# Taking 1/re from VectorE's reciprocal and one product, in place of a logarithm, an exponential and two correction steps

## What was changed

VectorE takes the reciprocal of re as soon as re is loaded, and one product with im gives the ratio. ScalarE's Ln and Exp for 1/re are gone, and so are VectorE's product of re with the inverse and the correcting step. The old correction left the ratio's sign turned; the sine's scale now takes the minus sign. Two waits are added for the loads that overwrite a unit's input. In VectorE's list the reciprocal stands mostly where the check or the first product stood, the product where the correcting step stood.

```diff
+                    sp.wait_ge(squares_done, 1)          # load_a, u == 2
+                    sp.wait_ge(squares_done, u - 1)      # load_a, later units
-            def log_re(u):            # ScalarE
-                nc.scalar.activation(unit.ratio, unit.a[:, 0, :], ACT.Ln).then_inc(log_re_done, 1)
-            def inverse_re(u):        # ScalarE
-                nc.scalar.activation(unit.ratio, unit.ratio, ACT.Exp, scale=-1.0).then_inc(inverse_re_done, 1)
...
-                nc.scalar.activation(unit.sin, unit.sin, ACT.Sin, scale=math.pi / 2).then_inc(sines_done, 1)
+                nc.scalar.activation(unit.sin, unit.sin, ACT.Sin, scale=-math.pi / 2).then_inc(sines_done, 1)
...
-            def ratio0(u):            # VectorE
-                nc.vector.tensor_tensor(unit.a[:, 1, :], unit.a[:, 1, :], unit.ratio, ALU.mult).then_inc(ratio0_done, 1)
-            def inverse_check(u):
-                nc.vector.tensor_tensor(unit.checked, unit.a[:, 0, :], unit.ratio, ALU.mult).then_inc(inverse_checked, 1)
-            def ratio_step(u):
-                nc.vector.scalar_tensor_tensor(out=unit.ratio, in0=unit.checked, scalar=2.0, in1=unit.a[:, 1, :],
-                                               op0=ALU.subtract, op1=ALU.mult).then_inc(ratio_done, 1)
+            def inverse_of_re(u):
+                if u == 0:
+                    dve.wait_ge(loaded_re, 16)
+                else:
+                    dve.wait_ge(loaded_a[u % 4], 16 * (u // 4 + 1))
+                if unit.before is not None:
+                    dve.wait_ge(atan_done, unit.before + 1)
+                nc.vector.reciprocal(unit.ratio, unit.a[:, 0, :]).then_inc(inverse_re_done, 1)
+            def ratio(u):
+                if u == 0:
+                    dve.wait_ge(loaded_a[0], 16)
+                dve.wait_ge(inverse_re_done, u + 1)
+                nc.vector.tensor_tensor(unit.ratio, unit.ratio, unit.a[:, 1, :], ALU.mult).then_inc(ratio_done, 1)
...
-            inverse_check(0)          # the start of VectorE's list
-            ratio0(0)
+            inverse_of_re(0)
             abs2(0)
             abs2(1)
-            ratio_step(0)
-            ratio0(1)
-            inverse_check(1)
-            ratio_step(1)
+            ratio(0)
+            inverse_of_re(1)
+            ratio(1)
             log_step(0)
             log_scan(0)
```

More of the change, by code:

```diff
@@ L161, in __init__ @@
                 self.log2, self.eps = self.squares[:, 0:w], self.squares[:, w:2 * w]
-                self.ratio, self.checked, self.cos, self.sin = (room[:, i * w:(i + 1) * w] for i in range(2, 6))
+                self.ratio, self.cos, self.sin = (room[:, i * w:(i + 1) * w] for i in (2, 4, 5))
                 if self.pair:
@@ L259, in gated_scan_mixer_mlp_kernel @@
         log_abs2_done = sem("log_abs2_done")
-        log_re_done = sem("log_re_done")
         inverse_re_done = sem("inverse_re_done")
@@ L264, in gated_scan_mixer_mlp_kernel @@
         log_eps_done = sem("log_eps_done")
-        ratio0_done = sem("ratio0_done")
-        inverse_checked = sem("inverse_checked")
         ratio_done = sem("ratio_done")
@@ L697, in square @@
                 nc.scalar.activation(unit.squares, unit.a.rearrange("p x c -> p (x c)"), ACT.Square).then_inc(squares_done, 1)
-            def log_re(u):
[L700 to L708, removed]
-                nc.scalar.activation(unit.ratio, unit.a[:, 0, :], ACT.Ln).then_inc(log_re_done, 1)
-            def inverse_re(u):
-                unit = Unit(u)
-                act.wait_ge(log_re_done, u + 1)
-                nc.scalar.activation(unit.ratio, unit.ratio, ACT.Exp, scale=-1.0).then_inc(inverse_re_done, 1)
             def log_abs2(u):
@@ L734, in log_eps @@
                 nc.scalar.activation(eps, eps, ACT.Ln).then_inc(log_eps_done, 1)
-            def inverse_of_re(u):
-                log_re(u)
-                inverse_re(u)
             def log_magnitude(u):
@@ L879, in slot @@
                 use_logs()
-                prepare(n + 2, square, inverse_of_re, log_magnitude)
+                prepare(n + 2, square, log_magnitude)
                 if j == ST:
@@ L929, in rest @@
                 square(3)
-                log_re(3)
-                inverse_re(3)
                 inverse_mag(2)
@@ L955, in rest @@
                 use_logs()
-                log_re(4)
                 keep_khat(3, 1)
@@ L963, in rest @@
                 keep_khat(4, 0)
-                inverse_re(4)
                 round_turns(3)
@@ L991, in rest @@
                 use_logs()
-                log_re(5)
                 round_turns(4)
                 round_piece(act, 2)
-                inverse_re(5)
                 grow_q(4)
@@ L1018, in rest @@
                 use_logs()
-                log_re(6)
                 round_piece(act, 6)
                 round_piece(act, 4)
-                inverse_re(6)
                 log_abs2(5)
@@ L1046, in rest @@
                 inverse_mag(6)
-                log_re(7)
                 round_turns(6)
@@ L1059, in rest @@
                 square(7)
-                inverse_re(7)
                 keep_khat(8, 1)
@@ L1074, in rest @@
                 use_logs()
-                log_re(8)
                 round_x(6)
@@ L1079, in rest @@
                 grow_q(7)
-                inverse_re(8)
                 shrink_k(7)
@@ L1100, in rest @@
                 use_logs()
-                log_re(9)
-                inverse_re(9)
                 round_turns(8)
@@ L1138, in rest @@
                 use_logs()
-                log_re(10)
-                inverse_re(10)
                 relu_hidden(22)
@@ L1185, in _ @@
             use_logs()
-            log_re(0)
-            inverse_re(0)
             square(0)
             square(1)
-            log_re(1)
             log_abs2(0)
-            inverse_re(1)
             inverse_mag(0)
@@ L1206, in _ @@
             decay(0)
-            log_re(2)
             square(2)
-            inverse_re(2)
             abs_of_turns(0)
@@ L1247, in abs2 @@
                 nc.vector.tensor_tensor(unit.eps, unit.log2, unit.eps, ALU.add).then_inc(abs2_done, 1)
-            def ratio0(u):
+            def inverse_of_re(u):
                 unit = Unit(u)
-                dve.wait_ge(squares_done, u + 1)
-                dve.wait_ge(inverse_re_done, u + 1)
-                nc.vector.tensor_tensor(unit.a[:, 1, :], unit.a[:, 1, :], unit.ratio, ALU.mult).then_inc(ratio0_done, 1)
-            def inverse_check(u):
-                unit = Unit(u)
-                dve.wait_ge(inverse_re_done, u + 1)
-                nc.vector.tensor_tensor(unit.checked, unit.a[:, 0, :], unit.ratio, ALU.mult).then_inc(inverse_checked, 1)
-            def ratio_step(u):
-                unit = Unit(u)
-                dve.wait_ge(ratio0_done, u + 1)
-                dve.wait_ge(inverse_checked, u + 1)
-                nc.vector.scalar_tensor_tensor(out=unit.ratio, in0=unit.checked, scalar=2.0, in1=unit.a[:, 1, :],
-                                               op0=ALU.subtract, op1=ALU.mult).then_inc(ratio_done, 1)
+                if u == 0:
[6 more added lines that the diff above has]
+            def ratio(u):
+                unit = Unit(u)
+                if u == 0:
+                    dve.wait_ge(loaded_a[0], 16)
+                dve.wait_ge(inverse_re_done, u + 1)
+                nc.vector.tensor_tensor(unit.ratio, unit.ratio, unit.a[:, 1, :], ALU.mult).then_inc(ratio_done, 1)
             def ratios(u):
-                ratio0(u)
-                inverse_check(u)
-                ratio_step(u)
+                inverse_of_re(u)
+                ratio(u)
             def log_step(u):
@@ L1554, in rest @@
                 sum_turns(2)
-                inverse_check(3)
+                inverse_of_re(3)
                 log_step(2)
@@ L1561, in rest @@
                 wrap(2)
-                ratio0(3)
                 mask(2, 0)
@@ L1566, in rest @@
                 carry_turns(2)
-                ratio_step(3)
+                ratio(3)
                 hat(4, 0)
@@ L1585, in rest @@
                 abs2(4)
-                ratio0(4)
+                inverse_of_re(4)
                 grown_qk(3)
@@ L1593, in rest @@
                 mask(5, 1)
-                inverse_check(4)
                 log_step(4)
-                ratio_step(4)
+                ratio(4)
                 hat(6, 0)
@@ L1620, in rest @@
                 add_mixed(0, 5)
-                inverse_check(5)
+                inverse_of_re(5)
                 rest_u(0, 3)
                 rest_u(0, 4)
-                ratio0(5)
                 rest_hidden(0)
@@ L1632, in rest @@
                 hat(7, 1)
-                ratio_step(5)
+                ratio(5)
                 rest_hidden(1)
@@ L1651, in rest @@
                 abs2(6)
-                ratio0(6)
+                inverse_of_re(6)
                 grown_qk(5)
@@ L1656, in rest @@
                 carry_turns(5)
-                inverse_check(6)
-                ratio_step(6)
```

(26 more changed lines are left out.)

## What the kernel has to compute

```python
# a_re is uniform in 0.85..0.95, a_im normal with 0.1
mag = np.sqrt(a_re * a_re + a_im * a_im)
scale = np.minimum(mag, 0.999) / (mag + 1e-06)
a_re_n, a_im_n = (a_re * scale, a_im * scale)
for t in range(S):
    new_re = ar * S_re - ai * S_im
    new_im = ar * S_im + ai * S_re
    S_re, S_im = (new_re + k[t] v[t]^T, new_im)
    y[:, :, t] = np.einsum('bhd,bhde->bhe', q[:, :, t], S_re)
# then token mixing, channel mixing, layer norm and a second channel MLP
```

## Where the time went without the edit

| | before |
|---|---|
| median of 3 runs | 849.91 us (847.83 to 851.72) |
| the profiled execution's own time | 848.06 us |
| its span | 846.3 us |
| TensorE (PE) busy | 805.4 us, 95% |
| VectorE (DVE) busy | 468.1 us, 55% |
| ScalarE (ACT) busy | 408.6 us, 48% |

### Profiler output for the unedited kernel

The page is one execution under the profiler, slowest core; times in us unless marked ns, Lnnn a source line. Parts: engine busy times, 40 slices in busy tenths (PEclk is TensorE's granted clock), DMA queues, the critical chain, the costliest instruction groups (busy, mean ns, idle before and its releaser), DMA issues.

```text
span 846.3 us, 16402 instructions
## 1 busy us (share of the span) xinstructions
PE 805.4 (95%) x6839; PEld 788.7 (93%) x6839; DVE 468.1 (55%) x811; ACT 408.6 (48%) x746; POOL 26.7 (3%) x39
## 2 busy tenths in 40 slices
PE   0588999999999999999999999999999999999998
PEld 0478999999999999999999999999999999999998
DVE  7999987778667868676724642543133223312122
ACT  8997878776576775677642421322112112211111
POOL 1001010100000000000000000000000000000000
PEclk9999999999999999999999999999999999999999
DMA  9657543443233334122407100000020001000000
GB/s 362 227 167 241 165 127 103 131 128 113 85 86 86 112 110 144 29 86 67 131 3 252 57 1 1 1 1 28 1 84 2 29 29 57 29 1 29 1 29 30
DMA packets 46701, 71.16 MB, mean 84 GB/s; under 512 B 5024, under 2 KB 38048, under 8 KB 46112
## 3 DMA queue, kind: packets, MB, share of 16 engines
q1 hardware_dynamic: 46624, 70.09, 26.0%
HBM read 42.86 MB, written 8.26 MB: 60 GB/s over the span
## 4 chain that ended last, share of the span: by engine, by line
PE 86%; ACT 2%; SPq 2%; DMA 1%; DVE 1%; issue 1%; ACTq 0%; DVEq 0%
PE bank L380 25%; PE bank L382 24%; PE bank L381 24%; PE bank L1887 4%; PE bank L1905 2%; PE bank L1911 2%; SPq L539 1%; PE bank L1924 1%; PE bank L1873 1%; PE bank L1984 1%; DMA v_t<-in_v_cols_dram 1%; PE bank L2057 1%; DMA rows<-hats 1%; ACT L685 0%; ACT turned_x L902 0%
## 5 line engine op out<-in xcount | busy, mean ns | idle before, releaser
L864 ACT ACTIVATE hidden<-bank 128x384 fp32r<-128x384 f32 x192 | 93.8, 490 | 340.0 <-PE bank L382 340.0
L1435 DVE SCALAR_TENSOR_TENSOR hidden<-bank,hidden 128x384 fp32r<-128x384 f32 x192 | 106.0, 553 | 270.5 <-ACT hidden L864 270.4
L380 PE MATMUL bank<-ch,hidden 128*128 128x384 f32 x576 | 192.7, 335 | 0.3
L382 PE MATMUL bank<-ch,hidden 128*128 128x384 f32 x576 | 192.7, 335 | 0.0
L381 PE MATMUL bank<-ch,hidden 128*128 128x384 f32 x576 | 192.4, 334 | 0.0
L380 PEld LDWEIGHTS bank<-ch,hidden 128*128 128x128 f32 x576 | 108.1, 188 | 1.5 <-issue 1.1
L382 PEld LDWEIGHTS bank<-ch,hidden 128*128 128x128 f32 x576 | 108.1, 188 | 0.0
L381 PEld LDWEIGHTS bank<-ch,hidden 128*128 128x128 f32 x576 | 108.1, 188 | 0.0
L380 PE MATMUL bank<-turned_x,ch 128*128 128x384 f32 x288 | 101.2, 351 | 0.3 <-DVE hidden L1435 0.3
L382 PE MATMUL bank<-turned_x,ch 128*128 128x384 f32 x288 | 96.7, 336 | 0.0
L381 PE MATMUL bank<-turned_x,ch 128*128 128x384 f32 x288 | 96.6, 336 | 0.0
(11 more groups left out here) (182 smaller groups left out, 1315.4 us busy)
## 6 DMA issues: line engine op xcount, KB each, us to landing
rows<-hats SPq DMA_DIRECT2D x120, 128.5 KB, 2.5
a_t<-in_a_rows_dram SPq DMA_DIRECT2D x18, 384.0 KB, 4.1
qk_t<-in_qk_rows_dram SPq DMA_DIRECT2D x18, 384.0 KB, 3.8
v_t<-in_v_cols_dram SPq DMA_DIRECT2D x24, 192.0 KB, 3.9
plain_ch<-in_moe_w_ch_dram SPq DMA_DIRECT2D x6, 768.0 KB, 6.1
out_dram<-x_u SPq DMA_DIRECT2D x24, 192.0 KB, 2.0
x_kept_dram<-x_u SPq DMA_DIRECT2D x18, 192.0 KB, 2.7
x_u<-x_kept_dram SPq DMA_DIRECT2D x18, 192.0 KB, 3.3
```

The costliest lines, as they stand in the source:

```text
L380: nc.tensor.matmul(ps, lhs_h, rhs_h, start=first, stop=False, skip_group_check=True)
L382: return nc.tensor.matmul(ps, lhs_l, rhs_h, start=False, stop=final, skip_group_check=True)
L864: nc.scalar.activation(hid_h[:, m % NHID, :], hid_ps[m % 2][:, 0:HALF], ACT.Relu).then_inc(hidden_rounded, 1)
L1435: nc.vector.scalar_tensor_tensor(out=hid_l[:, m % NHID, :], in0=hid_ps[m % 2][:, 0:HALF], scalar=0.0, in1=hid_h[:, m % NHID, :].bitcast(F3 ...
```

## Measured

New time over old: 1.021, so slower.

The changed kernel takes 867.95 us (median of 6 runs, 866.28 to 871.03) against 849.68 us before (6 runs): a ratio of 1.021 with a 95% interval of 1.0191 to 1.0228, so 16 to 19 us slower. The profiled execution after is one of its slower ones (869.22 us, span 867.4) and the one before one of its faster ones (848.06 us), so the two profiles lie 21.1 us apart, some 3 us more than the medians, and shifts read from the traces are to be taken so.

A forecast was written before the change was run, and what follows sets the result against it. The prediction took VectorE to bound the start and TensorE to bound from 135 us on. Reciprocals in units 0 to 4 add 16 us and later ones nothing, giving 866 us, range 847 to 878; slower 0.78.

The forecast's parts named there:

- The other side that the prediction named: Reciprocal runs as one pass, VectorE's start 3.6 us shorter, 846 us; chances: faster by over 0.5% 0.14, within 0.5% 0.08.
- The price of the reciprocal: On VectorE, a float32 division assumed to cost about seven passes: 6.4 us for a wide unit, 3.2 for a narrow one.
- the prediction's estimate of 20 us: VectorE's start, units 0 to 4: with eight passes per reciprocal, the added time would be about 20 us.
- The delay at the start: Before about 81 us, VectorE's list bounds; units 0 to 4 add 2.3 + 4.6 + 4.6 + 2.3 + 2.3 = 16 us.
- Beyond 81 us VectorE has room, and I add nothing: Units after the start: VectorE has room for 2.3 us more per unit, so nothing is added.

## Afterwards

### Why the prediction was right, and which two of its terms were wrong

The forecast was 866 us and the measured time is 867.95 us. The main cause is the one that it named: a float32 reciprocal on VectorE costs several passes, in a list that has no room for it at the start (and, which it did not foresee, not enough later). With the reciprocal alone replaced by a product of the same shape, and everything else as changed, the kernel took 848.61 us against 850.58 before; with it 867.95. The other side that the prediction named, a reciprocal that runs as one pass, was put at 3.6 us of gain; with that product the gain was 2.0 us, 0.2%, and at the start VectorE waited for ScalarE for 4.35 us, against 2.59 before.

**The price of the reciprocal was set too high.** With no row for it, the prediction assumed seven passes, 6.4 us for 768 elements and 3.2 for 384. Measured are 4.95 and 2.54 us, where a product takes 0.95 and 0.55: 5.2 and 4.6 products. By the difference of the two widths it is 6.26 ns for each element ((4947 - 2543) / 384) against 1.05 ns ((952 - 550) / 384), six to one. The Trainium skill, "VectorE: DVE Perf Modes", section "First, the fixed hardware budget", describes the operation as an iterative divide with a repeat count of 8. Taken as eight passes, as the prediction's estimate of 20 us did, that is more than the trace shows: 6.0 by the element, 5.2 for the wide unit.

**The delay at the start was therefore oversized.** That VectorE's list sets the start held: it is busy 28.66 of 30 us from 30 to 60 us, and each unit's reciprocal shows as a step in the start times of what stands behind it. But the sum for units 0 to 4 was 16 us, and the last hats of the start (VectorE's products that the matrix products of the scan need) come 9.6 us later: 3.7 us from units 0 and 1 together, 3.1 from unit 2, 1.7 and 1.1 from units 3 and 4. At the measured price the prediction's own sum gives 9.8 us: 3.05 more for each of three wide units, 1.44 for each of two narrow ones, less the 2.25 us for which VectorE had waited for ScalarE at the start. With the reciprocal in these five units alone the kernel was 10.9 us slower. A further 2.9 us came in before the first token-mixing sum, in a stretch where TensorE's granted clock was half; 2.3 of them went when the clock was held up there by filler products. They need not be the reciprocal's: with it in units 5 to 20 alone the clock was half in the same stretch and 3.15 us came in there, before the first reciprocal. That would account for the 3 us by which the two profiles lie further apart than the medians, but it is not shown, since only one execution of the kernel before has a trace.

**"Beyond 81 us VectorE has room, and I add nothing" was wrong, and it made up for the first error.** With the reciprocal in units 5 to 20 alone the kernel was 8.3 us slower, though VectorE was busy only 78.9 of 105 us before, from 135 to 240 us. The error was to take the room as an average. VectorE's instructions run in order, and TensorE waits for some of them: it is their place in the list that counts. One case, VectorE's timeline after: TensorE's next products, the scores, need the bank that the mask at 189.77 (L1322) reads out, and the reciprocal (L1213) stands ahead of that mask:

```profile
186.03 0.95 DVE L1295 TENSOR_TENSOR qk_t<-qk_t,grow 128x768 f32<-128x768 f32 x1
186.90 2.55 DVE L1213 RECIPROCAL scratch<-a_t 128x384 f32<-128x384 f32 x1
189.36 0.49 DVE L1203 TENSOR_TENSOR scratch<-scratch 128x384 f32<-128x384 f32 x1
189.77 0.68 DVE L1322 TENSOR_TENSOR scratch<-bank,causal 128x512 f32<-128x512 f32 x1
191.77 0.69 DVE L1322 TENSOR_TENSOR scratch<-bank,causal 128x512 f32<-128x512 f32 x1 [1.32 <-PE bank L1830]
```

The same place before: one product (L1258, 0.55 us) stands where the reciprocal is now.

```profile
170.07 0.95 DVE L1341 TENSOR_TENSOR qk_t<-qk_t,grow 128x768 f32<-128x768 f32 x1
170.94 0.55 DVE L1258 TENSOR_TENSOR scratch<-a_t,scratch 128x384 f32<-128x384 f32 x1
171.41 0.55 DVE L1247 TENSOR_TENSOR scratch<-scratch 128x384 f32<-128x384 f32 x1
171.88 0.68 DVE L1368 TENSOR_TENSOR scratch<-bank,causal 128x512 f32<-128x512 f32 x1
174.44 0.69 DVE L1368 TENSOR_TENSOR scratch<-bank,causal 128x512 f32<-128x512 f32 x1 [1.88 <-PE bank L1887]
```

From the start of the first instruction shown (q and k times their growth) to the start of this mask it is 3.74 us after and 1.81 us before, and TensorE, which did not wait there before, waits 2.12 us:

```profile
190.51 1.16 PE L1830 MATMUL bank<-rows 96*128 96x128 f32 x8 [2.12 <-DVE scratch L1322]
```

The two products that the change removes stood partly behind the mask or behind the splits that TensorE needs, so their 1.1 us came back too late to help. Elsewhere the wait passes through ScalarE: at two places, up to 251.6 and 374.7 us, it waits 2.92 us instead of 1.38 for the scan that stands behind the reciprocal, and its copy for TensorE's next transposes (L798), further down its list, comes late with it (two waits of 0.8 us). All waits of TensorE from 100 to 480 us make up 8.3 us, against 1.1 us before and 0.8 us with the product in the reciprocal's place.

**ScalarE's saving was worth nothing that can be seen.** It lost 42 instructions and 19.5 us of busy time, and with the plain pass in the reciprocal's place, where that saving is all there, the kernel gained 2 us in all.

So the direction was right by its mechanism, and the total by luck: two errors nearly cancelled, the start put 5 us too high (16 against 10.9) and the later units 8.3 us too low.

### What to carry to other kernels

A float32 reciprocal on VectorE is to be priced here as about five products of its size (4.95 us for 128x768 against 0.95; 2.54 for 128x384 against 0.55). In exchange for a logarithm, an exponential and two VectorE steps it can at best pay where VectorE is idle and nobody waits for what stands behind it; no run here shows such a place. The idle share of an engine in a stretch is no measure of the room for a longer instruction: look in its ordered list for the next instruction that the bottleneck engine waits for, and at how much earlier than needed that one ends. When a forecast's total fits, still take it apart; here one experiment for each half showed two terms off by 5 and 8 us in opposite directions. And when two single traces are compared, look whether a difference is there too where the change cannot act: the 2.9 us of half clock were.

### What the runs showed of the hardware that was not expected

The reciprocal's time grows at 6.26 ns for each element of a partition, six times a product's 1.05. TensorE's granted clock was lower in the changed kernel's trace: its mean from 30 to 60 us is 0.77 against 0.94, and it was half again from 90.0 to 96.8 us, around idle times of 1.94 and 1.26 us, where the sixteen products of one group (L1848) took 1.10 us; with ten filler products ahead, at the full clock, they took 0.67. With the fillers the clock fell at two later places, after waits of 1.27 and 2.14 us, where waits of 1.26 and 2.12 us had left it up without them. Nor is the half clock near 90 us the reciprocal's alone: with the reciprocal only in units 5 to 20 it was half from 81.3 to 88.0 us, from within 1.83 us of waiting for a DMA on, and with a plain product in its place its mean from 80.1 to 86.0 us was 0.71.
